# Attention scores in quarters of TensorE's array, unread products ahead of them, and fewer banks for the transposes

### What does this kernel compute?

```python
# q, k, v: (4, 8, 576, 64) fp32
scores = (1.0 / np.sqrt(64)) * np.matmul(q, k.transpose(0, 1, 3, 2))
rel = pos[:, None] - pos[None, :]
slopes = 2.0 ** (-8.0 * (np.arange(H) + 1) / H)          # one slope a head
bias = slopes[:, None, None] * -np.abs(rel)
mask = (rel >= 0) & (rel < 128)
scores = np.where(mask, scores + bias, -1e9)
attn = softmax(scores)
x = np.matmul(attn, v)                                    # -> (2304, 512), heads side by side
logits = x @ w_gate                                       # 8 experts; each takes at most 288 tokens
# every token goes to one expert by the sorted logits:  out[mask] = relu(x[mask] @ w1[e]) @ w2[e]
h = x @ w_in
out = (h * sigmoid(h)) @ w_out
```

### What does the change do?

- Scores: qT is now the plain transpose of both heads (no zeros), and each unit takes two products, one a head, in one quarter of the array each: head h is in rows 64h, and its output columns are 64 times h for even units and 64 times (1-h) for odd ones. Even and odd units have their own two banks each.
- The order of heads in the partitions of a unit's scores therefore differs by parity, so the bias has a copy for each parity, and the transposes of odd units write their two halves in reverse order.
- The transposed probabilities have one bank instead of two, and so have the gate's transposes and logits (the last pair uses two free score banks). The gate's last-tile transpose and its products each move one slot later.
- VectorE makes the bias of pairs 1 to 3 later, turns a pair's queries in one instruction, and has fewer memsets at the start.
- TensorE computes 18 products of the identity with itself, which nothing reads, ahead of the first scores.
- The last pair's end no longer waits for the previous logits to be added.

```diff
@@ -169,7 +170,13 @@
 def unit_col(u):
     return {0: KEYS, 1: KEYS + U, UNITS - 1: 0}.get(u, KEYS * (u % 2))
+def bank_col(u):
+    return KEYS if u == 0 else 0
 UNITS_TO = [0]
@@ -234,18 +241,22 @@
         xT = sb("xT", [P, TB * P])
         rel = sb("rel", [P, KEYS])
         masked = sb("masked", [P, KEYS])
-        slopes = sb("slopes", [P, PAIRS])
-        bias = sb("bias", [P, PAIRS, KEYS])
+        steep = sb("steep", [P, 2, KEYS])
+        bias = sb("bias", [P, PAIRS, 2, KEYS])
         wg = sb("wg", [P, DC, E])
         stage = [sb(f"stage{i}", [P, CH]) for i in range(2)]
-        s_ps, t_ps, o_ps, m_ps = pb("s_ps"), pb("t_ps"), pb("o_ps"), pb("m_ps")
+        s_ps = [pb("s_even"), pb("s_odd")]
+        t_ps, o_ps, m_ps = pb("t_ps", 1)[0], pb("o_ps"), pb("m_ps", 1)[0]
+        x_banks = [(m_ps, m_ps)] * (NG - 1) + [(s_ps[0][1], s_ps[1][1])]
         ident_ready = sem("ident_ready")
         rel_ready = sem("rel_ready")
         rows_ready = sem("rows_ready")
         pads_ready = sem("pads_ready")
-        slopes_ready = sem("slopes_ready")
+        steep_ready = sem("steep_ready")
         logits_ready = sem("logits_ready")
         bias_ready = sem("bias_ready")
         pool_seq = sem("pool_seq")
@@ -394,21 +404,21 @@
             def turn_x_main(g):
                 c = slice(P * (g % PAIRS), P * (g % PAIRS + 1))
-                if g >= 1:
-                    pe.wait_ge(x_taken, g)
+                if 1 <= g < NG - 1:
+                    pe.wait_ge(lg_added, g)
                 pe.wait_ge(norm_done, tiles_of_pair(g) if g + 1 < NG else TILES_TO[NS - 2])
                 for t in range(main_tiles(g)):
-                    last = nc.tensor.transpose(m_ps[0][:, P * t:P * (t + 1)], x_rows[:, t, c], ident[:])
+                    last = nc.tensor.transpose(x_banks[g][0][:, P * t:P * (t + 1)], x_rows[:, t, c], ident[:])
                 last.then_inc(x_turned, 1)
             def turn_x_end(g):
                 c = slice(P * (g % PAIRS), P * (g % PAIRS + 1))
-                if g >= 1:
-                    pe.wait_ge(lg_added, g)
+                if g < NG - 1:
+                    pe.wait_ge(x_taken, g + 1)
                 pe.wait_ge(norm_done, tiles_of_pair(g))
                 for n, t in enumerate(range(main_tiles(g), TB)):
-                    last = nc.tensor.transpose(m_ps[1][:, P * n:P * (n + 1)], x_rows[:, t, c], ident[:])
+                    last = nc.tensor.transpose(x_banks[g][1][:, P * n:P * (n + 1)], x_rows[:, t, c], ident[:])
                 last.then_inc(e_turned, 1)
             def gate_logits(g, tiles):
@@ -420,7 +430,7 @@
                 if tiles.stop == TB:
                     pe.wait_ge(e_taken, g + 1)
                 for t in range(tiles.start, tiles.stop):
-                    last = nc.tensor.matmul(m_ps[1][:, o + E * t:o + E * (t + 1)], xT[:, P * t:P * (t + 1)],
+                    last = nc.tensor.matmul(x_banks[g][1][:, o + E * t:o + E * (t + 1)], xT[:, P * t:P * (t + 1)],
                                             wg[:, g % PAIRS, :], start=True, stop=True)
                 if tiles.stop == TB:
                     last.then_inc(lg_done, 1)
@@ -431,19 +441,24 @@
                     pe.wait_ge(neg_ready, UNITS_TO[s - 1])
                 for g, u in slot_units(s):
                     if u == 0:
-                        pe.wait_ge(q_turned, 2 * (g + 1))
+                        pe.wait_ge(q_turned, g + 1)
                         pe.wait_ge(k_turned, g + 1)
                     k0, kw = unit_keys(u)
-                    c = unit_col(u)
-                    last = nc.tensor.matmul(s_ps[s % 2][:, c:c + kw], qT[g % 2][:, u, :], kT[g % 2][:, k0:k0 + kw],
-                                            start=True, stop=True)
+                    c = bank_col(u)
+                    for h in range(2):
+                        at, side = slice(U * h, U * (h + 1)), h ^ (u % 2)
+                        to = slice(U * side, U * (side + 1))
+                        last = nc.tensor.matmul(s_ps[u % 2][s % 2][to, c:c + kw], qT[g % 2][at, U * u:U * (u + 1)],
+                                                kT[g % 2][at, k0:k0 + kw], start=True, stop=True,
+                                                tile_position=(U * h, U * side))
                 last.then_inc(s_done, 1)
             def turn_probs(s):
                 pe.wait_ge(exp_done, UNITS_TO[s + 1])
-                if s >= 2:
-                    pe.wait_ge(pT_ready, s - 1)
+                if s >= 1:
+                    pe.wait_ge(pT_ready, s)
                 if s % 4:
                     pieces = [(0, p_even, 0), (1, p_odd, 0), (2, p_even, P), (3, p_odd, P)]
                 else:
@@ -452,8 +467,9 @@
                 for n, probs, at in pieces:
                     from_ = probs[:] if at is None else probs[s % 2][:, at:at + P]
                     region, parity = divmod(n, 2)
-                    to = t_ps[s % 2][:, 2 * P * region:2 * P * (region + 1)].rearrange("p (h u m) -> p h u m", h=2, u=2)
-                    last = nc.tensor.transpose(to[:, :, parity, :], from_, ident[:])
+                    to = t_ps[:, 2 * P * region:2 * P * (region + 1)].rearrange("p (h u m) -> p h u m", h=2, u=2)
+                    to = to[:, ::-1 if parity and (s % 4 or region) else 1, parity, :]
+                    last = nc.tensor.transpose(to, from_, ident[:])
                 last.then_inc(t_done, 1)
             def weighted_values(s):
@@ -480,7 +497,10 @@
                 last.then_inc(pv_done, 1)
             pe.wait_ge(ident_ready, 1)
-            pe.wait_ge(pads_ready, 4)
+            for _ in range(18):
+                nc.tensor.matmul(m_ps[:, 0:P], ident[:], ident[:], start=True, stop=True)
+            pe.wait_ge(pads_ready, 3)
             scores(0)
             scores(1)
             for s in range(NS):
@@ -492,12 +512,12 @@
                     weighted_values(s - 1)
                 if kind == 2 and g >= 1:
                     turn_x_main(g - 1)
+                if kind == 3 and g >= 1:
                     turn_x_end(g - 1)
-                if kind == 3 and g >= 1:
-                    gate_logits(g - 1, slice(0, TB))
+                if kind == 0 and g >= 2:
+                    gate_logits(g - 2, slice(0, TB))
             turn_x_main(NG - 1)
             weighted_values(NS - 1)
-            pe.wait_ge(lg_added, NG - 1)
             gate_logits(NG - 1, slice(0, main_tiles(NG - 1)))
             turn_x_end(NG - 1)
             gate_logits(NG - 1, slice(main_tiles(NG - 1), TB))
@@ -546,7 +566,7 @@
                 if s >= 2:
                     act.wait_ge(pv_done, s - 1)
                 w = slice(2 * P if s == 0 else 0, 2 * P if s == NS - 1 else 4 * P)
-                nc.scalar.activation(pT[s % 2][:, w], t_ps[s % 2][:, w], ACT.Copy).then_inc(pT_ready, 1)
+                nc.scalar.activation(pT[s % 2][:, w], t_ps[:, w], ACT.Copy).then_inc(pT_ready, 1)
             load_squares(act, q_rows, q, 0, q_loaded[0])
             exponentials(0)
@@ -554,7 +574,8 @@
                 g, kind = divmod(s, 4)
                 if kind == 3 and g >= 1:
                     copy_x(g - 1)
-                    copy_x_end(g - 1)
+                if kind == 0 and g >= 2:
+                    copy_x_end(g - 2)
                 if s + 1 < NS:
                     exponentials(s + 1)
                 copy_probs(s)
@@ -571,18 +592,12 @@
                     dve.wait_ge(s_done, 4 * (g - 1) + 1)
                 nc.vector.transpose(kT[g % 2][:], k_rows[g % RING_IN][:].rearrange("p n d -> p (n d)")).then_inc(k_turned, 1)
-            def turn_q(g, h):
+            def turn_q(g):
                 dve.wait_ge(q_loaded[g % RING_IN], 16 * 4 * (g // RING_IN + 1))
                 if g >= 2:
                     dve.wait_ge(s_done, 4 * (g - 1) + 1)
-                if (g, h) == (1, 0):
-                    dve.wait_ge(pads_ready, 4)
-                at = slice(U * h, U * (h + 1))
-                nc.vector.transpose(qT[g % 2][at, :, at],
-                                    q_rows[g % RING_IN][at].rearrange("p n d -> p (n d)").rearrange("p (u m) -> p u m", m=U)
-                                    ).then_inc(q_turned, 1)
+                nc.vector.transpose(qT[g % 2][:], q_rows[g % RING_IN][:].rearrange("p n d -> p (n d)")).then_inc(q_turned, 1)
             def add_logits(g):
@@ -641,8 +656,9 @@
                 for j, (g, u) in enumerate(slot_units(s)):
                     kw = unit_keys(u)[1]
                     c = unit_col(u)
-                    nc.vector.tensor_tensor_reduce(out=neg[s % RING_NEG][:, c:c + kw], in0=s_ps[s % 2][:, c:c + kw],
-                                                   in1=bias[:, g % PAIRS, KEYS - kw:KEYS], scale=-D ** -0.5, scalar=HUGE,
+                    at = slice(bank_col(u), bank_col(u) + kw)
+                    nc.vector.tensor_tensor_reduce(out=neg[s % RING_NEG][:, c:c + kw], in0=s_ps[u % 2][s % 2][:, at],
```

(54 more changed lines are left out.)

### What does the profiler show before the change?

The page is one execution under the profiler, slowest core; times in us unless marked ns, Lnnn a source line. Parts: engine busy times, 40 slices in busy tenths (PEclk is TensorE's granted clock), DMA queues, the critical chain, the costliest instruction groups (busy, mean ns, idle before and its releaser), DMA issues.

```text
span 860.2 us, 17129 instructions
## 1 busy us (share of the span) xinstructions
PE 827.4 (96%) x6459; PEld 773.0 (90%) x6459; DVE 494.5 (57%) x1590; ACT 330.3 (38%) x767; POOL 306.7 (36%) x336
## 2 busy tenths in 40 slices
PE   5999999937999999999999999999999999999997
PEld 5999999926988998999899888998998899899996
DVE  7778787665855666475655443756556566542111
ACT  3655566513323432433343224333432433343221
POOL 1443333502435323523433235234332623433223
PEclk9999999957999999999999999999999999999999
DMA  9887888305104303230430040404301240431000
GB/s 148 179 169 160 174 165 172 103 14 171 54 1 126 111 13 98 67 86 2 126 106 18 1 126 13 123 2 126 99 26 45 83 123 2 127 88 36 1 1 37
DMA packets 154626, 71.39 MB, mean 83 GB/s; under 512 B 98992, under 2 KB 140976, under 8 KB 154544
## 3 DMA queue, kind: packets, MB, share of 16 engines
q1 hardware_dynamic: 149200, 60.56, 28.7%
q0 software_dynamic: 2976, 9.44, 3.6%
q10 hardware_dynamic: 2368, 0.30, 0.3%
HBM read 60.83 MB, written 9.44 MB: 82 GB/s over the span
## 4 chain that ended last, share of the span: by engine, by line
PE 74%; DVE 3%; POOL 1%; issue 1%; DMA 1%; ACT 0%; SPq 0%; POOLq 0%; DVEq 0%
PE hp L1127 12%; PE hp L1128 11%; PE hp L1129 11%; PE acc L1212 8%; PE acc L1214 8%; PE acc L1213 8%; PE acc L1127 4%; PE acc L1129 4%; PE acc L1128 4%; PE rt L1079 2%; DVE test L1379 1%; DMA wa_raw<-in_moe_w_dram 1%; PE rt L1094 0%; DVE test L1375 0%; PE acc L1121 0%
## 5 line engine op out<-in xcount | busy, mean ns | idle before, releaser
L1055 POOL TENSOR_TENSOR h_l<-h_raw,h_h 128x256 fp32r<-128x256 f32 (+1 forms) x128 | 115.5, 903 | 265.5 <-ACT h_h L1336 265.3
L1605 DVE TENSOR_TENSOR h_raw<-hp,gate 128x256 f32<-128x256 f32 (+1 forms) x128 | 58.5, 457 | 179.9 <-ACT gate L1328 179.0
L1127 PE MATMUL hp<-xy_h,res_h 128*128 128x256 f32 (+1 forms) x512 | 154.0, 301 | 0.0
L1128 PE MATMUL hp<-xy_l,res_h 128*128 128x256 f32 (+1 forms) x512 | 151.4, 296 | 0.0
L1129 PE MATMUL hp<-xy_h,res_l 128*128 128x256 f32 (+1 forms) x512 | 151.2, 295 | 0.0
L1043 POOL TENSOR_TENSOR wb_l<-wb_raw,wb_h 128x512 fp32r<-128x512 f32 x64 | 86.6, 1354 | 125.6 <-ACT wb_h L1272 125.5
L1328 ACT ACTIVATE gate<-hp 128x256 f32<-128x256 f32 (+1 forms) x128 | 52.6, 411 | 195.4 <-PE hp L1129 193.7
L1212 PE MATMUL acc<-res_h,h_h 128*128 128x512 f32 x288 | 116.7, 405 | 0.0
L1214 PE MATMUL acc<-res_h,h_l 128*128 128x512 f32 x288 | 113.5, 394 | 0.0
L1213 PE MATMUL acc<-res_l,h_h 128*128 128x512 f32 x288 | 113.5, 394 | 0.0
L1127 PEld LDWEIGHTS hp<-xy_h,res_h 128*128 128x128 f32 x512 | 96.5, 188 | 3.6
(11 more groups left out here) (216 smaller groups left out, 1684.3 us busy)
## 6 DMA issues: line engine op xcount, KB each, us to landing
wa_raw<-in_moe_w_dram SPq DMA_DIRECT2D x64, 256.0 KB, 3.3
wb_raw<-in_moe_w_dram SPq DMA_DIRECT2D x64, 256.0 KB, 3.0
k_rows<-in_k_dram SPq DMA_DIRECT2D x64, 72.0 KB, 3.7
q_rows<-in_q_dram SPq DMA_DIRECT2D x60, 72.0 KB, 2.7
v_rows<-in_v_dram SPq DMA_DIRECT2D x32, 128.0 KB, 2.5
stage<-in_moe_w_in_dram SPq DMA_DIRECT2D x8, 512.0 KB, 4.6
x_rows<-x_rows_sb SPq DMA_DIRECT2D x16, 256.0 KB, 4.2
stage<-in_moe_w_out_dram SPq DMA_DIRECT2D x8, 512.0 KB, 4.3
```

Source lines behind the costliest of these rows:

```text
L1055: pool.tensor_tensor(h_l[:, cols], h_raw[:, cols], h_h[:, cols].bitcast(FP32), ALU.subtract).then_inc(g_low, 1)
L1127: nc.tensor.matmul(out_, weights_h, cols_h, start=start, stop=False)
L1128: nc.tensor.matmul(out_, weights_h, cols_l, start=False, stop=False)
L1605: nc.vector.tensor_tensor(h_raw[:, h_cols(s, f)], hp[(A_NO[s, f] - 1) % 2][:, 0:width], gate[:, 0:width], ALU.mult).then_inc(g_done, 1)
```

### What were the times without the change?

| what | value |
|---|---|
| median of 3 runs (lowest to highest) | 861.75 us (861.34 to 861.97) |
| time of the profiled execution | 861.91 us |
| its span in the profile | 860.2 us |
| TensorE matmul busy | 827.4 us (96%) |
| TensorE weight load busy | 773.0 us (90%) |
| VectorE / ScalarE / GpSimd busy | 494.5 / 330.3 / 306.7 us |
| scores, 128x192, records and mean | 224, 350 ns |
| values, 128x65, records and mean | 576, 269 ns |

### What did the forecast say?

The prediction took TensorE to bound the attention stage. From 861.75 us it took 20 for quarters, added 15 for changes, took 3.5 at the start and 0.5 at the end: about 853 us, range 843 to 872.

### What happened to the run time?

New time over old: 0.9962, so close to no change.

| what | before | after |
|---|---|---|
| median of 7 runs | 861.86 us | 858.51 us |
| ratio after / before | | 0.9962 (95% interval 0.9952 to 0.9973) |
| time of the profiled execution | 861.91 us | 858.17 us |
| its span | 860.2 us | 856.4 us |
| TensorE matmul / weight load busy | 827.4 / 773.0 us | 827.8 / 752.9 us |

The kernel is 3.35 us faster.

A forecast was written before the change was run, and what follows sets the result against it.

The forecast's parts named there:

- That TensorE bounds attention: Attention stage: TensorE busy 20.00 of every 20 us, so a change in its time per pair moves the end sixteen times that.
- All four quarters at work at once, 20 us saved: Attention scores: two products a unit, each in one quarter, halve the unit; 1.25 us less a pair, 20 us in all.
- Changes between quarters and full array, 15 us given back: Every attention slot: bare weight loads, up to 0.14 us before transposes and about 0.10 before scores; 15 us over 64 slots.
- The start, 3.5 us gained: Before the first scores: unread products take up most of TensorE's half-rate time; scores begin near 8.5 us instead of 9.13.
- The end, 0.5 us gained: Last pair: the removed wait and the spare banks shorten the pauses around 173 us by about 0.5 us.
- The single bank of transposed probabilities costs nothing: Attention slots: ScalarE's copy ends at 62.15 us, before the next transposes start at 62.74, so one bank costs 0 us.
- The rival, that a product's two records follow one another in order and only neighbours overlap: Scores: four products need five record times, 0.78 us instead of 0.61; kernel near 872 us; slower overall was given 0.40.

### Why the prediction missed

The forecast was 853 us, 8.75 us under the 861.75 us known then. The measured time is 858.5 us, 3.35 us faster (861.86 to 858.51). The main cause of the outcome is the scores in quarters of the array, one product a head, four at once: with them alone put back on the full array the kernel took 861.9 us, as before. In the steady part of attention a pair of heads takes 9.83 us with quarters and 10.11 us in the kernel before, and that is a difference of two larger terms. The step that failed is the size of the start's gain, 3.5 us forecast and 0.64 us measured; next to it the end cost 1 us where it was to save 0.5. Of the 5.4 us by which the forecast was off, the start is 2.9, the end 1.5 and the pairs 1.0.

- **That TensorE bounds attention** was right. It is busy for 20.00 us of 20 in both stretches read (30 to 50 and 130 to 150 us), before and after.
- **All four quarters at work at once, 20 us saved.** The mechanism was right: the two heads of two units ran as two rounds of four records, and with both units in the same two quarters the kernel took 875.3 us, its block of scores 0.80 us instead of 0.48. The size was off. The block was to halve, from 0.61 to 0.30 us, but a round takes 0.21 us, and the way out of the quarters is in the block too: 0.28 us without a weight load come before the first transpose. Scores and the transposes behind them lost 0.92 us a pair, 14.7 us over sixteen, with the way out already paid. The Trainium skill ("TensorEngine Tiling (Array Packing)", Key Properties) has different tiles load weights and compute in parallel, and this trace agrees: weight loads for four quarters began within 0.06 us.
- **Changes between quarters and full array, 15 us given back.** Right in kind. The forecast had 0.10 us into the quarters and 0.14 us out of them in each of 64 slots, 6.4 and 9 us. The way in cost more than that: the stretches ahead of the quarters grew by 0.62 us a pair, 9.9 us over sixteen. The way out is part of the 14.7 us above and was not measured alone. An unread product of 8 columns in a quarter, put among full-array transposes, cost 0.36 us, and the same on the full array 0.18 us. The same section of the Trainium skill says that changing the tiling mode drains TensorE; the difference of 0.18 us, for a product with smaller weight loads, is consistent with that and is what the way into the quarter and out of it costs here at least. Halving and changes were each off, and it is partly luck that their difference was not: net 5 us was forecast for sixteen pairs, and over the fourteen from the second pair to the last 14 x 0.286 = 4.0 us came.
- **The start, 3.5 us gained.** This failed. The 18 unread products did raise the clock in time (they took 6.4 us; the forecast's 7.6 us from 1.8 us on would have ended at 9.4 us, behind the 8.5 us that it gave for the first scores), and the first scores came at 8.17 us instead of 9.13. But the forecast looked at TensorE's rate alone and not at what feeds it. On VectorE the maxima of the second slot stood behind the turn of the second pair's keys, and those of the third behind the turn of its queries, and the turns could only start with their loads, at 10.58 and 12.63 us. The kernel before had the same order and already waited for the queries until 12.58 us; at half rate TensorE was busy all the same. Now TensorE had 0.90 us of work between 10 and 13 us, the granted clock over the next 4 us was 0.57 (about 3.4 us at 1.2 GHz), and the second pair's transposes came at 19.94 us instead of 20.58: 0.64 us gained. With those two turns moved back the clock stayed up, the second pair came 1.96 us earlier, and the kernel took 855.47 and 856.74 us in its two shortest executions. Even so the start gained 2.6 us and not 3.5. With full-array scores and the same unread products it gained 0.21 us.
- **The end, 0.5 us gained.** This failed. By the last pair's first transposes 5.72 us were gained (162.16 to 156.44 us), and from there to the last logits 2.04 us were lost. 1.22 us of that are gate products which now come one slot later and had made the second pair 1.07 us shorter, so they nearly cancel. 0.42 us are the last four gate products, 1.00 us instead of 0.58, because the clock had just fallen (granted clock 0.50 from 170.5 us on). Why it fell there is open: with the two turns moved back these products took 0.58 us, and in the profiled execution with full-array scores the clock fell earlier in the work, ahead of the last products with the values. The rest, 0.4 us, was not taken apart. The pause before the last products stayed at 0.56 us: it waits for a copy by ScalarE, not for what the change removed.
- **The single bank of transposed probabilities costs nothing** held in the steady part, where no wait for it shows; at the start and at the very end TensorE waited for ScalarE's copy out of that bank for 0.36 and 0.21 us.
- **The rival, that a product's two records follow one another in order and only neighbours overlap (0.78 us a block)**, did not happen (its own terms, 0.17 us more in 64 blocks, half of 15 us and 4 us gained, add up to about 876 us, not to the 872 it gave). The second records of the first products start at 60.72 us, after the first records of all four at 60.51. The Trainium skill ("TensorE: Matmul & The Clock Gate", The mechanism) has matmuls start in program order; if a product's two records count as two in that order, this trace does not agree.

In sum by what was measured: -0.64 at the start, 14 x -0.286 = -4.0 in the pairs, and +0.97 at the end (the 2.04 less the 1.07 of the moved gate products), together -3.7 us of attention; what follows it kept its length within 0.1 us.

### What carries over to other kernels?

Small products in quarters of the array pay only if enough of them run at once to cover the way in and out. Here two units' scores took 0.48 us with four at once instead of 0.61 us on the full array, but 0.80 us with two at once, and one small product in a quarter among full-array work cost 0.36 us, so gather the quarter work in few blocks, and price a block by its rounds plus what grows ahead of it and behind it.

Raising the clock early gains little unless what feeds TensorE can keep up (0.64 us here of 3.5 expected): look at the first wait after the warm-up, and move work that hangs on a load behind work that doesn't.

### What was not expected of the hardware?

- Without the unread products the quartered kernel ran at half rate until beyond 35 us (192-column scores took 0.59 us at 34.39 us and 0.38 us from 37.46 us on), though TensorE was busy all of the time from 13 us on, and it took 867.8 us or more. The kernel before, with full-array products and no warm-up, reached the full rate by 16.5 us (transposes 0.11 us apart). Why is open: no run tells whether the quarters or the pauses around them matter.
- Among full-array work, a product in a quarter costs more than one on four times the area. With 8 columns it took 0.36 us against 0.18 us on the full array.
- Two quarters in different rows and columns wrote the same PSUM bank at the same time, in different partitions: the first records of the two heads of an even unit began within 0.01 us of each other and ended together after 0.38 us. The odd unit's did the same in another bank.
